# First stage: scores of four units ahead, loads first, stores and weight sums of the jobs later

### Which function is being tuned?

```python
for c in range(nc):                       # 24 chunks of 32 queries, 4 x 8 heads
    q_c = q[:, :, c_start:c_end]
    k_full = concatenate([mem_k, k[:, :, l_start:r_end]], axis=2)
    v_full = concatenate([mem_v, v[:, :, l_start:r_end]], axis=2)
    scores = scale * matmul(q_c, k_full.transpose(0, 1, 3, 2))
    a = exp(scores - max(scores, axis=-1, keepdims=True))
    a = a / (sum(a, axis=-1, keepdims=True) + 1e-09)
    out[:, :, c_start:c_end] = matmul(a, v_full)
x = out.transpose(0, 2, 1, 3).reshape(3072, 512)
h = x @ w_in;   x = (h - tanh(h)) @ w_out                              # moe:  512 -> 2048 -> 512
h = x @ w_in2;  return (maximum(h, 0) + alpha * minimum(h, 0)) @ w_out2  # moe2
```

### What was edited?

The scores of four units, instead of three, stand ahead of the first turning on TensorE. SyncE's list is reordered: queries with keys and values come earlier, the store of the first job's sums comes after the loads of all queries and of seven units of values, the stores of the second and third job come after the first eight weight units, and the fifth job's load comes after the eighth load of values. On GpSimd the sums of job u follow the normalization of unit u + 1 instead of that of unit u.

```diff
-LEAD = 3
+LEAD = 4
...
-            for u in range(3):
+            for u in range(LEAD):
                 load_qk(u)
             load_v(0)
             load_job(0)
-            load_qk(3)
-            load_job(1)
             load_v(1)
             load_qk(4)
+            load_job(1)
             load_v(2)
+            load_qk(5)
+            load_v(3)
             load_job(2)
-            load_qk(5)
-            load_job(3)
-            store_job(0)
-            load_v(3)
             load_qk(6)
             load_v(4)
-            store_job(1)
+            load_job(3)
             load_qk(7)
+            load_v(5)
+            load_v(6)
+            store_job(0)
+            for n in range(3):
+                load_unit(n)
+            load_v(7)
             load_job(4)
-            load_unit(0)
-            load_unit(1)
-            load_unit(2)
-            load_v(5)
-            store_job(2)
-            load_v(6)
-            load_v(7)
             for n in range(3, FIRST):
                 load_unit(n)
+            store_job(1)
+            store_job(2)
             sp.wait_ge(x_taken, BU // 2)
             sp.dma_start(b11, xraw[:, 0, LO, :, :]).then_inc(x_copied, 16)
             sp.dma_start(b21, xraw[:, 1, LO, :, :]).then_inc(x_copied, 16)
...
-            for u in range(4):
+            normalize(0)
+            for u in range(1, JOBS0 + 1):
                 normalize(u)
-                job_sums(u)
-            normalize(4)
-            normalize(5)
-            job_sums(4)
-            normalize(6)
-            normalize(7)
+                job_sums(u - 1)
+            for u in range(JOBS0 + 1, BU):
+                normalize(u)
```

### What did one profiled run look like?

One profiled execution on the slowest core, in us unless ns is written; L12 is line 12 of the kernel. 1 busy time (PEld: TensorE's weight loads), 2 busy tenths in 40 slices (PEclk: granted clock), 3 DMA queues, 4 the chain that ended last, 5 costly groups with the idle time before them and its releaser, 6 DMA issues.

```text
span 1081.4 us, 18351 instructions
## 1 busy us (share of the span) xinstructions
PE 1041.1 (96%) x5760; PEld 837.0 (77%) x5760; DVE 845.3 (78%) x1288; ACT 713.0 (66%) x1354; POOL 501.6 (46%) x550
## 2 busy tenths in 40 slices
PE   5889999898999999999999999999899999999998
PEld 5767777677777788888878888866788888888886
DVE  5689888795888887777769588699578699488783
ACT  5766656493665667666677577595477596577763
POOL 5458886017877600699602656103655204555000
PEclk9899999999999999999999999999999999999999
DMA  9957777964877878476776433665433775433673
GB/s 328 321 172 232 234 239 240 286 183 144 270 232 239 261 228 267 118 247 214 246 247 199 156 98 99 195 199 168 157 106 98 227 235 160 155 95 117 193 212 103
DMA packets 191247, 214.12 MB, mean 198 GB/s; under 512 B 19120, under 2 KB 166576, under 8 KB 191152
## 3 DMA queue, kind: packets, MB, share of 16 engines
q1 hardware_dynamic: 191152, 212.95, 63.6%
HBM read 165.68 MB, written 46.14 MB: 196 GB/s over the span
## 4 chain that ended last, share of the span: by engine, by line
PE 80%; DVE 6%; POOL 4%; DMA 2%; ACT 2%; issue 1%; SPq 1%; ACTq 0%; DVEq 0%
PE ps L757 26%; PE ps L758 24%; PE ps L759 24%; POOL wr L1014 3%; PE ps L716 2%; DVE hl L1465 2%; PE ps L739 2%; PE ps L728 1%; DMA wraw<-w_scr 1%; DVE wr L1385 1%; DVE xraw L974 1%; DVE s L1454 1%; ACT hl L1198 1%; DMA wqk<-in_qk 0%; ACT yst L1209 0%
## 5 line engine op out<-in xcount | busy, mean ns | idle before, releaser
L1014 POOL TENSOR_TENSOR wr<-wraw,wr 128x256 fp32r<-128x256 f32 x376 | 356.8, 976 | 460.2 <-ACT wr L1124 458.7
L1465 DVE TENSOR_TENSOR hl<-s,hl 128x512 fp32r<-128x512 f32 x336 | 234.7, 713 | 66.8 <-ACT hl L1198 66.1
L757 PE MATMUL ps<-xs,wr 128*128 128x512 f32 x672 | 270.6, 403 | 9.6 <-POOL wr L1014 5.5
L757 PE MATMUL ps<-hl,wr 128*128 128x512 f32 x672 | 267.3, 398 | 9.8 <-DVE hl L1465 7.6
L758 PE MATMUL ps<-xs,wr 128*128 128x512 f32 x672 | 263.6, 392 | 0.0
L759 PE MATMUL ps<-xs,wr 128*128 128x512 f32 x672 | 263.5, 392 | 0.0
L759 PE MATMUL ps<-hl,wr 128*128 128x512 f32 x672 | 263.4, 392 | 0.0
L758 PE MATMUL ps<-hl,wr 128*128 128x512 f32 x672 | 263.1, 391 | 0.0
L1124 ACT CAST wr<-wraw 128x512 fp32r<-128x512 f32 (+1 forms) x356 | 207.0, 594 | 68.7 <-DMA wraw<-w_scr 50.5
L1198 ACT CAST hl<-s 128x512 fp32r<-128x512 f32 x336 | 201.5, 620 | 45.7 <-PE ps L759 42.6
L757 PEld LDWEIGHTS ps<-hl,wr 128*128 128x128 f32 x672 | 127.0, 189 | 48.5 <-issue 22.2
(11 more groups left out here) (71 smaller groups left out, 1111.1 us busy)
## 6 DMA issues: line engine op xcount, KB each, us to landing
wraw<-w_scr SPq DMA_DIRECT2D x384, 128.0 KB, 2.7
wraw<-in_w SPq DMA_DIRECT2D x288, 128.0 KB, 2.4
wr<-l_scr SPq DMA_DIRECT2D x192, 128.0 KB, 2.9
quarter<-in_w SPq DMA_DIRECT2D x32, 512.0 KB, 4.6
w_scr<-quarter SPq DMA_DIRECT2D x32, 512.0 KB, 4.2
l_scr<-wr SPq DMA_DIRECT2D x96, 128.0 KB, 2.2
wqk<-in_qk SPq DMA_DIRECT2D x32, 320.0 KB, 3.2
wv<-in_v SPq DMA_DIRECT2D x32, 192.0 KB, 3.3
```

The costliest lines, as they stand in the source:

```text
L757: pe.matmul(ps, w_hi, x_hi_, start=first, stop=False, skip_group_check=True)
L1014: pool.tensor_tensor(wr[:, n % WR, LO, :], wraw[:, n % WR, LO, :], wr[:, n % WR, HI, :].bitcast(F32), ALU.subtract).then_inc(w_lo, 1)
L1465: dve.tensor_tensor(hl[:, m % HR, LO, :], src[:, :], hl[:, m % HR, HI, :].bitcast(F32), ALU.subtract).then_inc(g_lo, 1)
```

### What were the times without the change?

| | |
|---|---|
| time, median of three runs | 1082.75 us (1082.06 to 1084.22) |
| the profiled execution's own time | 1083.32 us |
| its span in the trace | 1081.4 us |
| mean granted TensorE clock | 0.988 |
| TensorE matmuls busy | 1041.1 us, 96% |
| VectorE / ScalarE / GpSimd busy | 78% / 66% / 46% |
| chain that ended last, share of TensorE | 80% |

### Did it help?

The kernel needs nearly the same time, 0.31% more.

The change makes the kernel slower: 1086.16 us (median of 20 runs, 1081.08 to 1092.45) against 1082.40 us (median of 20, 1080.01 to 1085.91); ratio 1.0031, 95% interval 1.0019 to 1.0042, so some 3.4 us (the medians lie 3.8 us apart). The profiled execution took 1086.16 us, with a span of 1084.3 us.

What follows compares the result with a forecast made beforehand. The first 65 us bound the change, through the x copy landing at about 46 us again; GpSimd's delay makes the last x 2 us late, less 0.4 us of VectorE slack, about 1.5 us, giving 1084.2 us, range 1081.0 to 1086.6.

Steps and rivals of the forecast that it cites:

- one late transfer: First stage, GpSimd: the fifth job's quarter, queued behind some 11.4 MB, lands at about 38 us; GpSimd would be free at 36.5.
- the copy to land at about 46 us again: First stage, copy of x out of xraw that VectorE awaits: 14.7 MB queued at 334 GB/s, reordered but not reduced.
- GpSimd loses: GpSimd, before the seventh normalization: 3.1 us more weight sums and a late quarter move its start from 38.99 to about 41 us.
- Its size: GpSimd's delay: seventh normalization about 41 us, turning after it 43 instead of 40.97, last x 2 us late.
- at about 38 us: Landing time of the fifth job's quarter, queued behind some 11.4 MB, by the 334 GB/s rate.
- The slack of 0.4 us on VectorE: VectorE before it waits for the last x: 0.4 us absorbs part of 2 us delay, leaving about 1.5 us.
- the early scores and normalizations gain nothing at the end: First stage: early scores and normalizations, 1.5 us earlier each up to the fifth, do not shorten the time.
- The way to the other side: DMA queue: loads ahead of stores run at 350 GB/s, copy 2 us earlier, 1080.5 us; faster by over 0.2%: chance 0.16.

### Why was the prediction right in its direction, and where it was wrong?

Forecast were 1084.2 us, slower by 1.5, with a range of 1081.0 to 1086.6; measured were 1086.16 us and a ratio of 1.0031, some 3.4 us slower. The time lies just inside the range; a time slower by over 0.2%, as it came, had been given a chance of 0.32, and one within 0.2% the larger chance of 0.52. The forecast slowdown came from one late transfer and the runs show two, so it is in part luck that the range held.

The main cause is the new order of SyncE's list. With the old list and all else of the change the kernel took 1082.40 us (1.0002); with the new list alone 1085.66 us (1.0028). Two transfers that the first stage waits for come late by it: the copies of x, and the quarter of the fifth weight job. Each late transfer by itself keeps most of the loss or all of it: with the fifth job's sums moved behind the last normalization 1.0040 was left, with the second and third store moved behind the x copies 1.0026, with both moves 1.0000 (0.9983 to 1.0017). This last step rests on times; in the one trace with both moves, the slowest execution of its twelve, the first half of x itself came late, behind late queries.

- "The change reorders these bytes and removes none, so I expect the copy to land at about 46 us again": this step failed. VectorE got the copy at 47.81 us, 1.8 us late. Order counts as well as bytes. SyncE stood 5.9 us before a weight unit that needs the first store's landing, and the DMA engines fell to 229 GB/s from 35 to 40 us (308 before). Then it issued five weight units and two stores just ahead of the copies. The first half of x was complete at 40.1 us, 2.8 us later than before, and the copies issued at 40.72 us took 5.8 us each to land; with the two stores behind them 3.3 and 4.0 us. That x was later is not enough: with the old list it was complete only at 41.3 us, and the copy was in at 45.76 us.
- That GpSimd loses because the fifth job's sums stand ahead of the seventh normalization and wait for their quarter: right in the changed kernel's trace (3.68 us of waiting). With the two stores moved behind the x copies, which brought the copy in at 44.80 us in the profiled execution, the median still lost 0.26%.
- Its size was off. The quarter was to land "at about 38 us" by bytes alone; it landed at 40.93 us, issued at 30.20 us. Ahead of it in the list stand three weight units, whose issue took 4.35 us, and the eighth load of values, which waited 1.6 us for the first product with the values and took 2.93 us to issue. The late issue is not all of it: with the load moved ahead of these it was issued at 21.22 us and landed at 39.1 us. So the seventh normalization came at 44.09 us and not at 41, and the step after it at 45.61 us and not at 43; the second half of x was 3.48 us late and not 2.
- The slack of 0.4 us on VectorE, which took the forecast from 2 us of delay to 1.5, was misread. In the kernel before VectorE had already stood idle for 0.37 us when that x came, at 53.30 us, so a later x adds all its delay.
- That the early scores and normalizations gain nothing at the end: right, 1.0002 with these two alone.
- The way to the other side, a queue that runs better with loads first (350 GB/s): no run showed it. The engines, full, moved 11.2 MB in the first 35 us, against 11.7 MB before (sums of 5 us windows).

The Trainium skill, "DMA: Bandwidth & Descriptors", section "Queues, rings and completion order", says that SyncE has one ring on each of the 16 DMA engines, that a copy is split over up to 16 of them, and that each engine consumes its ring in order. The trace is in line with it: the fifth quarter, 512 KB, took 10.73 us behind what was queued, where the copies of x, 512 KB each, took 3.3 and 4.0 us with the two stores moved behind them.

The Trainium skill, "Perfetto Trace Analysis", section "DMA Instruction — HWDGE (DVE, Sync)", says that the profiled window of such an instruction begins when its waits are met and leaves out the moving of data. Here too: the issue of that quarter is a row of 0.43 us at 30.20 us, and its 10.73 us to landing show only in the chain of waits.

### What carries over to other kernels?

Where one engine issues all transfers in order, a transfer's time is set by the waits ahead of it in that list as much as by the bytes: before moving a store back, look for the load that reads it, and before moving a load back, for the waits of those it now stands behind. A stage with two late inputs ends with the later of them; when a fix gains nothing although its wait has vanished from the trace, look for the wait that took its place, and take both away before dropping the theory. And where the executions of one kernel lie several microseconds apart, a trace shows one of them: here the trace of a kernel that lost 0.26% was as fast as before, and that of one that lost nothing was its slowest.

### What was not expected of the hardware?

- Issuing is not always cheap. One load's issue by SyncE took 0.4 to 0.6 us in most rows, but 2.93 us in the changed kernel at 27.23 us and 4.94 us with the fifth job's sums moved to the end, while the DMA engines were full; a price by counting issues is then too low.
- With the engines full the rate still moved: 321 to 389 GB/s in 5 us windows between 5 and 35 us of the changed kernel, 329 to 382 before.
- The changed kernel's times spread over 11.4 us in 20 runs, those before over 5.9 us. That is not clearly the change's doing: in the sessions of the experiments the kernel before spread over 8.5 us (33 executions) and 10.8 us (29). No run was made on the cause.
